# Weight pieces requested when their slot is free, all early splits on GpSimd, and two buffers for the attention output

### Which function is being tuned?

```python
scores = q @ k.T / 8;  keep scores >= rowmax - 0.02, others -1e9
attn = exp(scores - rowmax) / (sum + 1e-9);  x = attn @ v          # x becomes 2304 x 512
h = x @ w_in                                                        # 512 x 2048
y = (max(h, 0) + alpha * min(h, 0)) @ w_out                         # 2048 x 512
out = (((y @ w1) * (y @ w2)) @ w3) @ w_out2                         # 512 x 1024 twice, 1024 x 1024, 1024 x 512
```

### What was edited?

SyncE asked for a weight piece two steps ahead of its split, from piece 16 on; now it asks two steps after the last step of the product whose pieces held the slot. The down weights (`w_out`) now take slots 0 to 7 and the up weights (`w_in`) slots 8 to 15, so that the up pieces can be asked for in the free slots while the products still read `w_out2` in slots 0 to 7. The products start at step 18 and no longer at step 12, and the steps of the splits are moved. VectorE's four splits among the first eight pieces go to GpSimd. `x_hl` has two buffers, by the parity of the pair, with a semaphore each for the stores.

```diff
-PIECE_STEPS = list(range(2, 12)) + [9 + 4 * i + 2 * m for i in range(1, FT) for m in range(2)]
-PIECE_STEPS += [45 + 6 * i // 5 for i in range(N_M1)]
-PRODUCT_STEPS = [12 + 4 * i + a for i in range(FT) for a in range(4)]
+PIECE_STEPS = [3, 4, 5] + list(range(9, 14)) + [15 + 4 * i + m for i in range(FT) for m in range(2)]
+PIECE_STEPS += [45, 46, 48, 49, 51, 52, 54, 55, 57, 58, 60, 61, 63, 64, 66, 67]
+PRODUCT_STEPS = [18 + 4 * i + a for i in range(FT) for a in range(4)]
...
 def by_vector(j):
-    return j % 2 == 1 and (j < FT or j >= EARLY)
+    return j % 2 == 1 and j >= EARLY
...
 def early_slot(k):
...
-    return k - N_WP if k < EARLY else k - EARLY - N_M1
+    return (k - N_WP + SLOTS // 2) % SLOTS if k < EARLY else k - EARLY - N_M1
+
+def product_before(k):
+    if 2 * FT <= k < N_WP + FT:
+        return (k - 2 * FT) // 2
+    return FT - 1 if N_WP + FT <= k < EARLY else None
+
+def load_step(k):
+    return 0 if k < 2 * FT else PRODUCT_STEPS[4 * product_before(k) + 3] + 2 + max(0, k - N_WP - FT) // 2
...
-        x_hl = sb("x_hl", [2, SEQ], F32R, attn)
+        x_hl = sb("x_hl", [2, 2, SEQ], F32R, attn)
...
             def load_piece(j):
                 slot = early_slot(j)
-                if N_WP <= j < EARLY:
-                    sp.wait_ge(s_wp, FT)
-                elif 2 * FT <= j < N_WP:
-                    sp.wait_ge(s_wp, (j - 2 * FT) // 2 + 1)
+                if product_before(j) is not None:
+                    sp.wait_ge(s_wp, product_before(j) + 1)
                 sp.dma_start(raw_a[:, 1, slot, :], weights[j]).then_inc(s_w_in[slot], 16)
...
-                    for j in range(2 * FT):
-                        load_piece(j)
-                for j in range(2 * FT, EARLY):
-                    if s == PIECE_STEPS[j] - 2:
+                for j in range(EARLY):
+                    if s == load_step(j):
                         load_piece(j)
...
             def x_hi(n, part):
                 if part % 2 == 0:
                     act.wait_ge(s_pv[part // 2], n + 1)
-                if part == 0 and n >= 1:
-                    act.wait_ge(s_xs, xs_stored(n))
-                    if n % PAIRS == 0:
-                        act.wait_ge(s_xd, 16 * (n // PAIRS))
-                dst, src = x_piece(part)
+                if part == 0 and n >= 2:
+                    act.wait_ge(s_xs[n % 2], 32 * (n // 2))
+                    act.wait_ge(s_xd, 16 * ((n - 1) // PAIRS))
+                dst, src = x_piece(n, part)
                 copy(dst[0], src).then_inc(s_xh, 1)
```

More of the change, by code:

```diff
@@ L139, in hidden_done @@
     return [(ck, f) for ck, f, left in hidden_ends(s)]
-def xs_stored(n):
-    return 32 * n
 def y_done(s):
@@ L308, in build @@
         s_xl = sem("x_lo_ready")
-        s_xs = sem("x_stored")
+        s_xs = [sem(f"x_stored_{i}") for i in range(2)]
         s_w_in = [sem(f"weight_piece_loaded_{i}") for i in range(SLOTS)]
@@ L387, in lo_part, with x_rest, x_half, x_piece @@
             return hi[DH:P, cols], raw[DH:P, cols], hi[DH:P, cols]
-        def x_rest(h):
+        def x_rest(par, h):
             rows = slice(h * DH, (h + 1) * DH)
             src = psum[rows, 4 + h, 0:2 * (MAIN + 1) * SQ].rearrange("p (a c) -> p a c", a=2)
-            dst = [x_hl[rows, hl, MAIN * P:].rearrange("p (a i) -> p a i", a=2) for hl in range(2)]
+            dst = [x_hl[rows, par, hl, MAIN * P:].rearrange("p (a i) -> p a i", a=2) for hl in range(2)]
             return dst, src[:, :, 0:SQ] if h else src[:, :, MAIN * SQ:]
-        def x_half(y):
+        def x_half(par, y):
             src = psum[:, 4 + y, 0:2 * (MAIN + 1) * SQ].rearrange("p (a t i) -> p t a i", a=2, t=MAIN + 1)
-            dst = [x_hl[:, hl, 0:MAIN * P].rearrange("p (t a i) -> p t a i", t=MAIN, a=QD)[:, :, 2 * y:2 * y + 2, :]
+            dst = [x_hl[:, par, hl, 0:MAIN * P].rearrange("p (t a i) -> p t a i", t=MAIN, a=QD)[:, :, 2 * y:2 * y + 2, :]
                    for hl in range(2)]
             return dst, src[:, y:y + MAIN, :, :]
-        def x_piece(part):
-            return x_rest(part // 2) if part % 2 else x_half(part // 2)
+        def x_piece(n, part):
+            return x_rest(n % 2, part // 2) if part % 2 else x_half(n % 2, part // 2)
         def move(n, a, c):
@@ L462, in load_interleaved @@
                 if ck % 2 == 0:
-                    sp.wait_ge(s_xs, xs_stored(PAIRS * (ck // 2) + PAIRS - 1))
+                    for m in range(2):
+                        sp.wait_ge(s_xs[m], 16 * PAIRS * (ck // 2) + 64 - 32 * m)
                     sp.dma_start(xy[0][:, :, 0:PAIRS - 1, :].bitcast(F32), xs[ck, :, :, 0:PAIRS - 1, :])\
@@ L466, in load_interleaved @@
                 else:
-                    sp.wait_ge(s_xs, xs_stored(PAIRS * (ck // 2 + 1)))
+                    for m in range(2):
+                        sp.wait_ge(s_xs[m], 16 * PAIRS * (ck // 2 + 1))
                     sp.dma_start(xy[0][:, :, :, :].bitcast(F32), xs[ck]).then_inc(s_xa_in, 16)
@@ L475, in store_x @@
                         sp.wait_ge(s_h, FT * 2 * b)
-                    sp.dma_start(xy[0][:, :, kt, :].bitcast(F32), x_hl[:, :, 0:CH].bitcast(F32)).then_inc(s_xd, 16)
+                    sp.dma_start(xy[0][:, :, kt, :].bitcast(F32), x_hl[:, n % 2, :, 0:CH].bitcast(F32)).then_inc(s_xd, 16)
                 for part in range(2):
                     sp.dma_start(xs[2 * b:2 * b + 2, :, part, kt, :].rearrange("c p t -> p c t"),
-                                 x_hl[:, part, :].rearrange("p (c t) -> p c t", c=2).bitcast(F32)).then_inc(s_xs, 16)
+                                 x_hl[:, n % 2, part, :].rearrange("p (c t) -> p c t", c=2).bitcast(F32)).then_inc(s_xs[n % 2], 16)
             def load_chunk(src, ck, par):
@@ L505, in _ @@
                 if s == TILES * (NPAIR - 1) + LAG_X[1]:
-                    sp.wait_ge(s_xs, xs_stored(NPAIR - 1))
+                    for m in range(2):
+                        sp.wait_ge(s_xs[m], 16 * NPAIR - 32 * m)
                     sp.wait_ge(s_h, FT * INTER)
@@ L511, in _ @@
             sp.wait_ge(s_xd, 16 * BATCH)
-            sp.wait_ge(s_xs, xs_stored(NPAIR))
+            for m in range(2):
+                sp.wait_ge(s_xs[m], 16 * NPAIR)
             for y in range(2):
@@ L626, in unit @@
                     if kind == "h":
-                        w, rhs = w_a[:, wp, 2 * a + x // 4, (x % 4) * P:(x % 4 + 1) * P], xy[0][:, gp, a, :]
+                        slot = SLOTS // 2 + 2 * a + x // 4
+                        w, rhs = w_a[:, wp, slot, (x % 4) * P:(x % 4 + 1) * P], xy[0][:, gp, a, :]
                     else:
-                        w, rhs = w_a[:, wp, SLOTS // 2 + a, x * P:(x + 1) * P], g[:, gp, a, :]
+                        w, rhs = w_a[:, wp, a, x * P:(x + 1) * P], g[:, gp, a, :]
                     end = KD - 1 if kind == "h" else FT - 1
@@ L660, in _, with hidden @@
                     product(*product_at(s))
-            def hidden(cc, w, par, loads):
+            def hidden(cc, w, at, par, loads):
                 pe.wait_ge(s_xy_in[par], loads)
@@ L671, in hidden @@
                             last = mm(psum[:, f % 4, 0:CH],
-                                      w[:, wp, 2 * kt + f // 4, (f % 4) * P:(f % 4 + 1) * P],
+                                      w[:, wp, at + 2 * kt + f // 4, (f % 4) * P:(f % 4 + 1) * P],
                                       xy[par][:, xp, kt, :], start=(n == 0), stop=(n == 3 * KD - 1))
@@ L688, in down, with down_half @@
                     last.then_inc(done, 1)
-            def down_half(cc, w):
+            def down_half(cc, w, at):
                 pe.wait_ge(s_ye, KD * cc)
-                down(s_gl, FT * cc, lambda wp, f, m: w[:, wp, SLOTS // 2 + f, m * P:(m + 1) * P], s_y)
+                down(s_gl, FT * cc, lambda wp, f, m: w[:, wp, at + f, m * P:(m + 1) * P], s_y)
             pe.wait_ge(s_xl, X_PARTS * NPAIR)
@@ L696, in _ @@
             for ck in range(INTER, NCH):
-                hidden(ck, w_a, ck % 2, 16)
-                down_half(ck, w_a)
+                hidden(ck, w_a, SLOTS // 2, ck % 2, 16)
+                down_half(ck, w_a, 0)
             split_pieces(EARLY + N_M1)
             for ck in range(NCH):
-                hidden(NCH + ck, w_b, ck % 2, 16 * (ck // 2) + 32)
-                down_half(NCH + ck, w_b)
+                hidden(NCH + ck, w_b, 0, ck % 2, 16 * (ck // 2) + 32)
+                down_half(NCH + ck, w_b, SLOTS // 2)
             pe.wait_ge(s_ye, 2 * NCH * KD)
@@ L888, in _ @@
                     if (ck, f) == (INTER, min(B_PIECES)):
-                        act.wait_ge(s_xs, xs_stored(NPAIR))
+                        for m in range(2):
+                            act.wait_ge(s_xs[m], 16 * NPAIR)
                         for m in range(RAW):
@@ L1027, in _ @@
                     if (c, f) == (0, min(B_PIECES)):
-                        dve.wait_ge(s_xs, xs_stored(NPAIR))
+                        for m in range(2):
+                            dve.wait_ge(s_xs[m], 16 * NPAIR)
                         for m in range(RAW):
```

(3 more changed lines are left out.)

### Where does the old version spend its time?

One profiled execution on the slowest core, in us unless ns is written; L12 is line 12 of the kernel. 1 busy time (PEld: TensorE's weight loads), 2 busy tenths in 40 slices (PEclk: granted clock), 3 DMA queues, 4 the chain that ended last, 5 costly groups with the idle time before them and its releaser, 6 DMA issues.

```text
span 1088.7 us, 18200 instructions
## 1 busy us (share of the span) xinstructions
PE 999.0 (92%) x6848; PEld 906.0 (83%) x6848; DVE 523.3 (48%) x1378; ACT 418.7 (38%) x1000; POOL 467.8 (43%) x576
## 2 busy tenths in 40 slices
PE   1887956699989999999999999999999999999998
PEld 1665634577777777788999999999999999999998
DVE  6876967698989898961332222222111111111111
ACT  5644556465656565542333333333212111111211
POOL 4765677575757574631444444444212112111211
PEclk9998966899999999999999999999999999999999
DMA  6279787677787777687325332236210111011000
GB/s 253 86 209 248 212 227 239 163 204 211 194 211 203 209 195 209 169 210 232 147 81 199 126 120 113 113 137 275 106 45 29 60 66 44 23 66 44 23 23 23
DMA packets 53224, 156.39 MB, mean 144 GB/s; under 512 B 8208, under 2 KB 20496, under 8 KB 49424
## 3 DMA queue, kind: packets, MB, share of 16 engines
q1 hardware_dynamic: 42144, 122.78, 35.8%
q10 hardware_dynamic: 10992, 32.45, 10.8%
HBM read 79.05 MB, written 32.51 MB: 102 GB/s over the span
## 4 chain that ended last, share of the span: by engine, by line
PE 54%; DVE 14%; SPq 9%; DMA 8%; issue 5%; POOL 4%; ACT 4%; ACTq 1%; POOLq 0%
PE psum L685 19%; PE psum L718 19%; PE psum L671 10%; SPq L437 5%; DVE nmx L932 5%; DVE e_ring L945 4%; DMA raw_a<-weights 4%; DMA xs<-x_hl 3%; PE psum L631 3%; POOL g L1060 2%; SPq L440 2%; PE psum L594 1%; SPq L478 1%; DMA zbuf<-ybuf 1%; DVE g_raw L977 1%
## 5 line engine op out<-in xcount | busy, mean ns | idle before, releaser
L1060 POOL TENSOR_TENSOR g<-g_raw,g 128x288 fp32r<-128x288 f32 x192 | 159.0, 832 | 381.4 <-ACT g L914 234.9
L718 PE MATMUL psum<-xy,w_a 128*128 128x288 f32 x1536 | 206.1, 295 | 0.6 <-DVE y_buf L1044 0.6
L718 PEld LDWEIGHTS psum<-xy,w_a 128*128 128x128 f32 x1536 | 205.1, 188 | 0.8 <-DVE y_buf L1044 0.8
L577 PE MATMUL psum<-ks,qs 128*128 128x288 f32 x640 | 122.1, 321 | 58.8 <-DVE e_ring L945 46.8
L577 PEld LDWEIGHTS psum<-ks,qs 128*128 128x128 f32 x640 | 102.0, 206 | 76.4 <-DVE e_ring L945 41.6
L1089 POOL TENSOR_SCALAR e_ring<-e_ring,rden,uni 128x576 f32<-128x576 f32 x144 | 119.3, 829 | 65.3 <-DVE rden L956 54.3
L945 DVE SCALAR_TENSOR_TENSOR e_ring<-psum,thr,e_ring 128x576 f32<-128x576 f32 x144 | 115.4, 802 | 40.7 <-ACT e_ring L797 40.2
L797 ACT ACTIVATE e_ring<-psum,nmx 128x576 f32<-128x576 f32 x144 | 106.7, 741 | 73.0 <-DVE nmx L932 72.7
L977 DVE SCALAR_TENSOR_TENSOR g_raw<-g_raw,beta_sb,psum 128x288 f32<-128x288 f32 x128 | 65.7, 514 | 124.4 <-ACT g_raw L833 124.3
L932 DVE TENSOR_REDUCE nmx<-psum 128x1 f32<-128x576 f32 x144 | 108.4, 752 | 18.1 <-PE psum L577 17.7
L911 ACT COPY g_raw<-psum 128x288 f32<-128x288 f32 x64 | 25.6, 400 | 236.1 <-PE psum L718 236.1
(11 more groups left out here) (53 smaller groups left out, 1111.6 us busy)
## 6 DMA issues: line engine op xcount, KB each, us to landing
zbuf<-ybuf SPq DMA_DIRECT2D x96, 180.0 KB, 4.5
raw_a<-weights SPq DMA_DIRECT2D x56, 256.0 KB, 6.2
zbuf<-ybuf SPq DMA_DIRECT2D x96, 144.0 KB, 4.3
xy<-xs SPq DMA_DIRECT2D x12, 1152.0 KB, 5.1
q_raw<-q ACTq DMA_DIRECT2D x16, 576.0 KB, 5.0
xs<-x_hl SPq DMA_DIRECT2D x32, 288.0 KB, 6.3
ys<-xy SPq DMA_DIRECT2D x8, 1152.0 KB, 4.4
xy<-ys SPq DMA_DIRECT2D x8, 1152.0 KB, 5.0
```

What stands on the lines that cost most here:

```text
L577: last = mm(dst, qs[:, par, at:at + P], ks[:, par, part, h, cols], start=(m == 0), stop=(m == 2 * len(terms) - 1))
L718: last = mm(psum[:, 2 * ab + f % 2, 0:CH], w_a[:, wp, slot, (f % 4) * P:(f % 4 + 1) * P], xy[c][:, xp, kt, :], start=(n == 0), stop=(n == ...
L1060: sub = lambda out_, a, hi: nc.gpsimd.tensor_tensor(out_, a, hi.bitcast(F32), ALU.subtract)
```

### How fast was the old version?

| what | value |
|---|---|
| time, median of 3 (lowest to highest) | 1094.51 us (1094.43 to 1095.94) |
| profiled execution: time, span | 1090.52 us, 1088.7 us |
| TensorE busy | 999.0 us (92%) |
| VectorE busy | 523.3 us (48%) |
| ScalarE busy | 418.7 us (38%) |
| GpSimd busy | 467.8 us (43%) |
| DMA | 156.39 MB, mean 144 GB/s |
| first, last start of the score exponential (tiles 0 and 143) | 19.7 us, 474.1 us |

### What happened to the run time?

Change in run time: -3.2%.

The changed kernel takes 1060.0 us (median of 4, 1054.4 to 1061.3) where the kernel before takes 1094.5 us (median of 4, 1089.5 to 1095.9): a ratio of 0.9683, 95% interval 0.9637 to 0.9729. The two profiled spans are 1088.7 us and 1058.1 us, 30.6 us apart. Three lines of the trace after say where: the exponential (one per tile), the first matmul of the fill, and the products. Columns: duration in ns min/median/max, then first and last start in us.

The account below looks back on a forecast made before the run. The prediction took DMA volume, about 37.7 MB at some 235 GB/s, to bound the stretch at 20 to 216 us. Its sum was 1094.5 - 29 (early requests) - 4 (x buffers) = 1061.5 us, given as 1062, range 1048 to 1077 us.

Parts of the forecast that it names:

- The waits named: Step program: ScalarE's eight weight-piece waits at 20 to 216 us, 44.9 us, on the path; five x-buffer waits, 14.1 us.
- the first term: At 20 to 216 us: earlier weight requests shorten the stretch to about 167 instead of 196 us, 29 us saved.
- What part comes back: At 20 to 216 us: of 44.9 us only 29 return, since about 37.7 MB must pass at some 235 GB/s.
- The first steps: Early steps: GpSimd takes VectorE's four splits, 1.28 us each, and the late product start leaves pieces ready; no own term.
- a lower floor: At 20 to 216 us: VectorE's busy time, 149.5 us less four splits of up to 1.28 us, below the DMA time.
- The two x buffers: Stretch where TensorE is busy 254.5 of 270 us: five ScalarE waits, 14.1 us, go; 4 us counted as saved.
- The other side: Early stretch: 45 us saved come back as other waits, time about 1099 us; chance 0.03 for slower.
- three things: SyncE standing at new early waits for products, denser DMA traffic delaying block moves, GpSimd's extra splits holding the first products.

### Why was the prediction right, and where its reasons were off?

The forecast was 1062 us (1048 to 1077), a sum of 29 us saved before the fill and 4 us in it. Measured: 1060.0 us, a ratio of 0.9683 (0.9637 to 0.9729); by the traces, which place 30.6 us of the 34.5 us between the medians, 23.5 us before the fill, 5.8 us in it and 1.3 us after. The waits named and the parts they lay in were right. The size of the first term was partly luck, as its reason didn't hold.

**The main cause.** In the kernel before, weight pieces were asked for two steps ahead of their split, behind a pair's block moves and x stores in SyncE's order, and ScalarE, which makes every tile's exponential, stood 44.9 us for them. Asked for as soon as their slot falls free, they cost it 7.9 us. With the late requests put back in the changed kernel, the waits were 40.3 us again, the first fill matmul moved from 182.8 to 202.9 us, and the ratio to the kernel before was 0.9933 (0.9907 to 0.9959). With the early requests alone in the kernel before, the fill matmul started at 182.6 us and the ratio was 0.9771 (0.9739 to 0.9803). That these waits lay on the path was right. The prediction had no term for TensorE's clock: before the fill its matmuls took 129.1 us instead of 137.0 us, at a granted clock of 0.88 instead of 0.84, and this is a third of the 23.5 us if it all lay on the path, which isn't shown.

**What part comes back: size near, reason wrong.** The prediction held that of 44.9 us only 29 would return, since 37.7 MB had to pass at some 235 GB/s. This step failed. The changed kernel moved 303 GB/s over 27 us. With most product stores and loads of v left out, 4.4 MB less before the fill, the stretch was 6.3 us shorter, not 17.6 us, while the rate fell from 225 to 206 GB/s. Volume is a part of it at most.

In the changed kernel the waiting moved to the block moves between transpose and values product: TensorE's wait for them grew from 0.5 us to 9.5 us before the fill, and their landings, none of which stood on the chain before, make up 28.9 us of it. They hardly got slower (median 5.4 us against 5.3 us, longest 9.4 against 8.9 us); that the waits for weight pieces had hidden them is an inference. When the last such wait, 7.9 us, was removed by splitting pieces three steps later, the profiled fill started at 185.1 us and the ratio was 0.9729 (0.9698 to 0.9761), no better. But their landings aren't what sets the time in general: with the steps and VectorE's splits of before, and the rest of the change kept, they landed later (median 6.5 us), TensorE waited 3.2 us for them, and the fill still started at 181.6 us. With the early requests alone the three were 6.3, 3.2 and 182.6 us. What sets the new start of the fill stays open.

The Trainium skill, "DMA: Bandwidth & Descriptors", section "Issuing engines are not separate DMA queues", says that DMAs run on the same 16 engines and interleave, whichever engine started them. The traces are in line with it, though none shows it directly: with the early requests alone put into the kernel before, the rate before the fill rose from 197 to 225 GB/s, and block moves issued by the same instructions landed in a median of 6.3 us, at most 11.7 us, instead of 5.3 and 8.9 us.

**The first steps: missed.** VectorE's four splits were counted as a lower floor only, and the late product start as free. In fact the first exponential came at 14.5 instead of 19.7 us: no weight split stands ahead of keys and queries on ScalarE any more (first score matmul at 8.5 instead of 11.9 us), and none between them and the first maximum on VectorE, where three took 1.9 us. In the traces none of these 5.2 us was left at the fill: with the steps and VectorE's splits of before, and the rest of the change kept, the first exponential was at 20.1 us and the fill matmul at 181.6 us. That trace is of its kernel's fastest execution, though. The ratio was 0.9739 (0.9697 to 0.978) against 0.9683 (0.9637 to 0.9729); the intervals overlap, so the worth of the moved steps stays open. Six to eight steps of lead were counted for most pieces; the moved steps left pieces 28 to 31 only three to five, and there the 7.9 us were waited. With the steps of before each piece had seven or more, and none was waited for.

**The two x buffers: right.** 4 us were counted; the stretch from the fill to the last exponential fell by 5.8 us, and with one buffer in the changed kernel it was 267.9 us again (267.8 before, 262.0 with two). Over all kernels profiled it was 265.8 to 267.9 us with one buffer and 262.0 to 264.6 us with two, so 1 to 6 us is what the traces bear, and the 4 us lie within it.

**The other side.** The case against the change feared three things that would bring all 45 us back, at about 1099 us. SyncE did stand at its new waits for products, 9.2 us, and TensorE did wait for block moves, 9.5 us. The third didn't appear: with GpSimd's extra splits and the later products, TensorE's wait of 7.8 us for split pieces went. Together they gave back a part only.

### What carries over to other kernels?

A request that is issued in order on a shared queue must be placed by what stands ahead of it, not by how many steps its data needs: here two steps were about 7 us (55 steps between the first exponential at 19.7 us and the fill at 206.3 us), enough for a load's median of 6.2 us and far too few behind the 15.8 us in which SyncE issued a pair's moves and stores. Work out when the slot falls free and ask then. And expect such waits to return in part at the next transfer in line: before you call a stretch bandwidth-bound, take bytes away and see whether the rate holds. Nor does a long wait on the chain name the bound: here removing the last piece wait gained nothing.

### What did the runs show that was not expected?

The issue of one block move took SyncE between 0.5 and 2.2 us (median about 0.7 us). In the changed kernel twelve moves with two x stores held its queue for 14.6 us (127.6 to 142.2 us), so that requests due at step 51 went out when ScalarE had reached its split of step 54.

The DMA engines' share of 0.89 at 238 GB/s in the kernel before, which looked close to full, was no ceiling: the changed kernel showed 274 GB/s at 0.96 and 303 GB/s at 1.02 over 27 us. The share is a sum of packet times and passed 1 here, so it didn't tell what room was left.
